# The second w3 tile as a split product, and a new order of the first loads

## What was changed

`WHOLE` goes from 2 to 1: only tile 0 is multiplied whole. Tile 1 is loaded in one transfer behind all four pieces of w_out, cast on ScalarE behind the casts of the pieces, subtracted on VectorE ahead of the fourth piece, and multiplied as three split products ahead of the first burst, in the order high by high, low by high, high by low. The pieces move ahead in ScalarE's queue, SyncE's loads of chunk 0 and what follows start when the third piece has landed instead of the second, `half_masks` moves behind the casts, and the transposes of the table of k come behind the third piece. The numbers of the semaphore waits follow.

```diff
-WHOLE = 2
+WHOLE = 1
...
-    OWN = WHOLE + 1
+    OWN = 3
...
-        sp.wait_ge(s_st[1], 16)
+        sp.wait_ge(s_st[2], 16)
         load_krT(0)
         load_kr(0)
...
         start_w3_half(0, 0)
         start_piece(0)
-        start_w3_half(1, 0)
         start_piece(1)
         start_w3_half(0, 1)
-        start_w3_half(1, 1)
         start_piece(2)
         start_piece(3)
+        act.dma_start(w3_raw[:, 1, :, :], moe_w3t[1]).then_inc(s_w3[1], 16)
         act.wait_ge(s_y2, 1)
         nc.scalar.activation(first_cosine[:, :], half_pi[:, :], ACT.Sin, bias=half_pi[:, :], scale=-1.0)
-        half_masks()
         for i in range(NWO):
             piece(i)
+        w3t_high(1)
+        half_masks()
         act.wait_ge(s_tabT, 1)
...
         piece(0)
         piece(1)
         piece(2)
+        w3t_low(1)
+        piece(3)
         scale_k_dims(0)
         scale_r_dims(0)
-        piece(3)
         w34_low(0)
         w3t_low(2)
...
-            if i == 1:
+            if i == 2:
                 pe.wait_ge(s_pairs, 2)
                 pe.wait_ge(s_masks, 2)
...
+        pe.wait_ge(s_wth, 1)
+        pe.wait_ge(s_sth, NWO)
+        for t in range(NF):
+            w34_highs(1, t)
+        pe.wait_ge(s_wtl, 1)
+        for t in range(NF):
+            w34_low_high(1, t)
+        pe.wait_ge(s_stl, NWO)
+        for t in range(NF):
+            ins = w34_high_low(1, t)
+        ins.then_inc(s_w34, 1)
         first_burst()
-        for f in range(WHOLE, NF):
+        for f in range(2, NF):
```

More of the change, by code:

```diff
@@ L398, in _ @@
         load_v(0)
-        sp.dma_start(w3_raw[:, WHOLE, :, :], moe_w3t[WHOLE]).then_inc(s_w3[WHOLE], 16)
+        sp.dma_start(w3_raw[:, 2, :, :], moe_w3t[2]).then_inc(s_w3[2], 16)
         sp.dma_start(w3_fourth[:, :, :], moe_w3t[OWN]).then_inc(s_w3_own, 16)
@@ L584, in _ @@
         scale_k(1)
-        pool.wait_ge(s_wtl, 1)
+        pool.wait_ge(s_wtl, 2)
         times_u(1)
@@ L599, in _ @@
         decay_first(3)
-        pool.wait_ge(s_wtl, 4)
+        pool.wait_ge(s_wtl, 5)
         times_u(3)
@@ L696, in start_w3 @@
             else:
-                act.wait_ge(s_wtl, 1 if ft == OWN + 3 else ft - OWN - 1)
+                act.wait_ge(s_wtl, 2 if ft == OWN + 3 else ft - OWN)
             act.dma_start(w3_raw[:, w3_slot(ft), :, :], moe_w3t[ft]).then_inc(s_w3[w3_slot(ft)], 16)
@@ L1303, in w34_high_low @@
         def w34_high_low(ft, t):
-            return mm(p_acc[ft % KT][:, 0:DM], w3t_h[:, ft % 2, t, :], wo_l[:, t, :], start=False, stop=False)
+            return mm(p_acc[ft % KT][:, 0:DM], w3t_h[:, ft % 2, t, :], wo_l[:, t, :], start=False,
+                      stop=ft < 2 and t == NF - 1)
         def w34_low_high(ft, t):
-            return mm(p_acc[ft % KT][:, 0:DM], w3t_l[:, ft % 2, t, :], wo_h[:, t, :], start=False, stop=t == NF - 1)
+            return mm(p_acc[ft % KT][:, 0:DM], w3t_l[:, ft % 2, t, :], wo_h[:, t, :], start=False, stop=ft >= 2 and t == NF - 1)
         def w34_whole(ft, t):
@@ L1342, in _ @@
                 w34_highs(f, t)
-            if f == WHOLE + 1:
+            if f == 3:
                 burst(1, 0)
-            if f == WHOLE:
-                pe.wait_ge(s_stl, NWO)
             for t in range(NF):
                 w34_high_low(f, t)
-            if WHOLE + 2 <= f <= WHOLE + HC:
-                burst(f - WHOLE, f - WHOLE - 1)
+            if 4 <= f <= 5:
+                burst(f - 2, f - 3)
             pe.wait_ge(s_wtl, f - WHOLE + 1)
```

## The program it belongs to

```python
# attention: B, H, S, D = 4, 8, 768, 48, a recurrence over the tokens
for t in range(S):
    cur = np.einsum('bhd,bhe->bhde', u[None] * kt, vt)
    y[:, :, t] = np.einsum('bhd,bhde->bhe', rt, state + cur)
    state = w[None, :, :, None] * state + np.einsum('bhd,bhe->bhde', kt, vt)
x = y.transpose(0, 2, 1, 3).reshape(B * S, H * D)      # 3072 x 384
# first block: w1, w2 384x1024, w3 1024x1024, w_out 1024x384
x = ((x @ w1) * (x @ w2)) @ w3 @ w_out
# second block: w_in 384x2048, w_out 2048x384
h = x @ w_in
return (h * np.cos(h)) @ w_out2
```

## The kernel as it stood

| what | value |
|---|---|
| median of three runs | 789.76 us (789.26 to 791.92) |
| the profiled execution's own time | 789.46 us |
| its span | 788.0 us |
| PE (TensorE) busy | 782.1 us, 99% |
| DVE (VectorE) busy | 429.9 us, 55% |
| ACT (ScalarE) busy | 376.2 us, 48% |
| POOL (GpSimd) busy | 349.4 us, 44% |
| granted TensorE clock, mean | 0.999 |
| DMA | 57.32 MB, mean 73 GB/s |

### Its profile

One profiled execution on the slowest core, in us unless ns is written; L12 is line 12 of the kernel. 1 busy time (PEld: TensorE's weight loads), 2 busy tenths in 40 slices (PEclk: granted clock), 3 DMA queues, 4 the chain that ended last, 5 costly groups with the idle time before them and its releaser, 6 DMA issues.

```text
span 788.0 us, 15798 instructions
## 1 busy us (share of the span) xinstructions
PE 782.1 (99%) x6500; PEld 674.0 (86%) x6500; DVE 429.9 (55%) x639; ACT 376.2 (48%) x647; POOL 349.4 (44%) x278
## 2 busy tenths in 40 slices
PE   8999999999999999999999999999999999999998
PEld 6999999888998889998888888888888888888886
DVE  7987755444545433123388555546554554654553
ACT  4534222222222212223467667656665765665664
POOL 2647766565656652222134434324333442433432
PEclk9999999999999999999999999999999999999999
DMA  9775344342434321202221010000001001001001
GB/s 334 272 248 169 90 151 149 94 141 78 145 99 145 91 86 32 71 18 63 61 80 41 1 41 0 1 28 14 1 1 40 1 1 40 1 1 40 1 1 40
DMA packets 47594, 57.32 MB, mean 73 GB/s; under 512 B 21793, under 2 KB 34210, under 8 KB 47522
## 3 DMA queue, kind: packets, MB, share of 16 engines
q1 hardware_dynamic: 34898, 45.83, 18.0%
q10 hardware_dynamic: 12624, 10.49, 4.2%
HBM read 46.86 MB, written 9.44 MB: 71 GB/s over the span
## 4 chain that ended last, share of the span: by engine, by line
PE 95%; DMA 2%; POOL 1%; issue 1%; DVE 0%; ACT 0%; DVEq 0%; SPq 0%; POOLq 0%; ACTq 0%
PE p_h L1166 25%; PE p_acc L1166 12%; PE p_a L1166 12%; PE p_b L1166 12%; PE p_out L1388 8%; PE p_out L1385 8%; PE p_out L1384 8%; PE p_y L1206 2%; PE p_s L1190 2%; PE p_y L1202 1%; PE p_acc L1315 1%; DMA stage_a<-in_moe_w 1%; PE p_acc L1301 1%; PE p_acc L1304 1%; PE p_kv L1194 1%
## 5 line engine op out<-in xcount | busy, mean ns | idle before, releaser
L628 POOL TENSOR_TENSOR g_l<-g,g_h 128x512 fp32r<-128x512 f32 x96 | 149.9, 1561 | 241.6 <-ACT g_h L816 241.6
L492 POOL TENSOR_TENSOR g_l<-g,g_h 128x384 fp32r<-128x384 f32 (+1 forms) x56 | 71.2, 1272 | 133.2 <-ACT g_h L665 133.2
L1115 DVE TENSOR_TENSOR g<-angle,p_h 128x512 f32<-128x512 f32 x96 | 65.8, 686 | 109.1 <-ACT angle L825 109.1
L1385 PE MATMUL p_out<-g_h,wq_h 128*128 128x512 f32 x288 | 112.0, 389 | 0.0
L1166 PE MATMUL p_h<-y_h,wi_l 128*128 128x512 f32 x288 | 112.0, 389 | 0.0
L1166 PE MATMUL p_h<-y_l,wi_h 128*128 128x512 f32 x288 | 112.0, 389 | 0.0
L1166 PE MATMUL p_h<-y_h,wi_h 128*128 128x512 f32 x288 | 112.0, 389 | 0.0
L1384 PE MATMUL p_out<-g_h,wq_l 128*128 128x512 f32 x288 | 112.0, 389 | 0.0
L967 DVE TENSOR_TENSOR g<-g,p_b 128x384 f32<-128x384 f32 (+1 forms) x56 | 34.2, 610 | 112.6 <-PE p_b L1166 111.6
L816 ACT CAST g_h<-g 128x512 fp32r<-128x512 f32 x96 | 59.7, 622 | 67.4 <-PE p_out L1388 42.2
L660 ACT COPY g<-p_a 128x384 f32<-128x384 f32 (+1 forms) x56 | 29.4, 525 | 115.4 <-PE p_a L1166 113.5
(11 more groups left out here) (117 smaller groups left out, 1636.8 us busy)
## 6 DMA issues: line engine op xcount, KB each, us to landing
krT_raw<-in_kr_dims SPq DMA_DIRECT2D x24, 512.0 KB, 4.1
kr_raw<-in_kr_tokens SPq DMA_DIRECT2D x24, 384.0 KB, 5.0
v_raw<-in_v_tokens SPq DMA_DIRECT2D x24, 192.0 KB, 5.1
x_raw<-y_transposed SPq DMA_DIRECT2D x24, 192.0 KB, 2.5
out<-out_sb SPq DMA_DIRECT2D x17, 256.0 KB, 2.0
stage_b<-in_moe_w_in SPq DMA_DIRECT2D x8, 384.0 KB, 3.0
stage_b<-in_moe_w_out SPq DMA_DIRECT2D x8, 384.0 KB, 3.0
y_transposed<-yT ACTq DMA_DIRECT2D x24, 96.0 KB, 2.6
```

The source lines that it names most:

```text
L492: nc.gpsimd.tensor_tensor(g1_l[:, n % 2, cols], g1[:, n % 2, cols], g1_h[:, n % 2, cols].bitcast(F32), ALU.subtract).then_inc(s_gl, 1)
L628: nc.gpsimd.tensor_tensor(g2_l[:, par, :], g2[:, par, :], g2_h[:, par, :].bitcast(F32), ALU.subtract).then_inc(s_g2l, 1)
L1115: nc.vector.tensor_tensor(g2[:, n % 2, :], angle[:, n % 2, :], p_h[n % 4][:, :], ALU.mult).then_inc(s_g2, 1)
L1385: mm(bank[t][:, :], wq_h[:, f, cols], g2_h[:, f % 2, :], start=False, stop=False)
```

## On the chip

Change in run time: +0.34%.

The changed kernel takes 792.68 us (median of 9 runs, 791.68 to 793.5) against 789.64 us before (9 runs, 789.24 to 791.92): the ratio is 1.0034, with a 95% interval of 1.0025 to 1.0042. It is slower by about 3.0 us, outside the forecast range of 788.5 to 792.2 us. The profiled execution of the changed kernel has a span of 791.2 us, 3.2 us over the 788.0 us of before.

The account below looks back on a forecast made before the run. The prediction took TensorE to bound the kernel. Saved work of 0.75 us against added delays of 0.7, 0.1 and 0.3 us summed to about +0.4 us, giving 790.2 us, with a range of 788.5 to 792.2 us.

Parts of the forecast that it names:

- the sum of -0.75 + 0.7 + 0.1 + 0.3 us: Ahead of the first burst: TensorE work saved, idling for tile 1, subtraction lag and VectorE delay; about +0.4 us in all.
- TensorE bounds the kernel: Whole kernel: TensorE busy 782.1 of 788.0 us, so a shift in its first 25 us moves the end about as much.
- a split tile costs TensorE 4.4 us and saves 0.75 us: Second w3 tile on TensorE: three split products take about 4.4 us, replacing one whole fp32 product of 5.16 us.
- the first tile, forecast to end near 11.4 us: TensorE from 5.5 us: first tile 5.2 us, transposes 0.4 us and a short wait for the third piece, ending near 11.4 us.
- tile 1 lands at about 11.0 us and TensorE idles 0.7 us for it: Split tile's load, last in its queue: lands about 11.0 us, then a 1.05 us cast; TensorE idles about 0.7 us.
- the 12.1 us forecast: Split tile on TensorE: its first product starts near 12.1 us, after the cast.
- The 0.1 us for the subtraction: Split tile's subtraction on VectorE: takes 1.68 us and ends at 13.8 us, 0.1 us behind the first product.
- VectorE adds 0.3 us at chunk 0's scaling: VectorE up to the second burst: the subtraction lies ahead of chunk 0's scaling, close to the limit, adding 0.3 us.
- The slow side of the forecast: Split tile's load: sharing transfers with chunk 0 can hold the tile back by over 1 us, giving 792 us.

## Afterwards

### Why the prediction was wrong

The main cause: the tokens of attention chunk 1 (the k and r that GpSimd scales) land 3.6 us later (22.6 against 19.0 us), and GpSimd, then VectorE, then TensorE wait for them in turn; in the traces TensorE is 3.26 us late from 105 us to the end of attention at 315 us. Shown by putting the loads back: with the load of w3 tile 4 asked for at 17.1 us instead of 11.9 us (15.2 us before the change), and the split product kept, the kernel was 0.4 us over the kernel before, not 3.0 us; with only SyncE's loads released by the second piece again, and chunk 0's scalings on VectorE as slow as after the change, it was level with it (789.95 against 789.92 us). Moving tile 4's load forward in the kernel before, with no split tile at all, cost 1.1 us.

- The step that failed is the sum of -0.75 + 0.7 + 0.1 + 0.3 us. It ended at the first burst and put the loads behind it at nothing: it reasoned that the queue asks for the same bytes, and left out when they are asked for. Two issue times moved, and both follow from the diff: SyncE's whole list of loads starts one piece later (1.2 us for chunk 1's tokens), and tile 4's load, released by tile 0's product, goes 3.3 us sooner because that product now ends by itself near 11.8 us. The DMA engines were full, and the tokens took 2.4 us longer; with tile 4's load moved back they took 2.2 us less again (8.3 against 10.5 us). The missing term is about 2.6 us, the 3.0 us measured less the 0.4 us of the sum. The trace gives the same size: the tokens are 3.6 us later, there was about 1 us to spare, and VectorE's sum of chunk 1 started 2.63 us later.
- That TensorE bounds the kernel, so that a delay in its first 25 us reaches the end and nothing later absorbs it: nearly right for what it says, but most of the delay arose later. TensorE was 0.84 us late at 25 us (26.19 against 25.35 us, behind the second burst) and 3.97 us late at the start of the two blocks over all tokens (53.39 against 49.42 us). Of these, 0.7 us were absorbed by 105 us, and 3.26 us stayed.
- That a split tile costs TensorE 4.4 us and saves 0.75 us: the cost was right in size, about 4.5 us (11.88 to 16.35 us). The saving was not seen: the two tiles with the transposes took 10.9 us before (5.51 to 16.43 us) and 10.7 us after (5.65 to 16.35 us), because the first tile, forecast to end near 11.4 us, ended near 11.8 us.
- That tile 1 lands at about 11.0 us and TensorE idles 0.7 us for it: a little too dark. Its cast began at 10.78 us and its first product at 11.88 us instead of the 12.1 us forecast, right behind the first tile, so the wait was near nothing. The 0.1 us for the subtraction did not come either: it took 1.23 us, not 1.68 us, and ended at 13.09 us, before the second product needed it.
- That VectorE adds 0.3 us at chunk 0's scaling: the first burst came 0.55 us later, about the sum's 0.4 us, but by luck in part: the terms ahead of it were off in both directions, and two traces can differ by 0.6 us without a cause in the kernel. TensorE stood 0.57 us for the scalings, for a reason that was not seen: they fell beside GpSimd's work and took 1.51 us each instead of 0.7 us.
- The slow side of the forecast named sharing of transfers, but with tile 1 as its victim and 792 us as its price. The victim was the next chunk, whose data in the kernel before was taken up by GpSimd at 19.02 us, worked on until 22.76 us, and wanted by VectorE's sum at 23.71 us: about 1 us to spare.
- With both loads as they were, the kernel was 0.4 us slower than before (790.47 against 790.08 us, an interval that reaches from 0.2 us faster to 1.3 us slower). That is the size of the forecast's sum for TensorE and VectorE alone, but it can't be told from zero, and it does not confirm the sum's terms: in its trace the first burst came 1.07 us later than before (17.44 against 16.37 us). How much of that rest is due to the slow scalings stays open: the old order of VectorE's list was run only with the loads late, where the time was 0.6 us lower (792.05 against 792.68 us), not clear of the scatter, and TensorE waited 0.96 us for the fourth piece in exchange.

### What to carry to other kernels

When a change lets a product end sooner, list what its semaphore releases: an early prefetch that nobody needs yet is not free while the DMA engines are full. Here one of 512 KB made the load that was waited for next 1.4 to 2.2 us slower. Follow the sum past the place of the change to the first load with little time to spare on each engine, and put loads that are not urgent behind those that are. Where two delays meet in one engine's ordered list, undoing either may give back nearly everything, so their costs are not to be added.

### What was not expected of the hardware

The load of tile 4, asked for on ScalarE's queue at 11.87 us, landed at 11.87 + 8.1 = 20.0 us, ahead of the 384 KB asked for on SyncE's queue at 12.09 us, which landed at 22.6 us behind three transfers of 512 KB that SyncE had asked for from 10.58 us on. So the younger queue was served beside the longer one, not behind it. The Trainium skill, page "DMA: Bandwidth & Descriptors", section "Issuing engines are not separate DMA queues", says that transfers run on the same 16 DMA engines and interleave whichever engine began them; these traces agree, with 2.2 us more for the 384 KB than when tile 4's load alone was moved back (10.5 against 8.3 us).

A two-input VectorE instruction of 128x512 fp32, the scaling of a chunk's k, took 0.68 us at 21.26 us, while GpSimd stood, and 1.50 us at 28.23 us, beside GpSimd's own scaling of k, in the changed kernel. The Trainium skill, page "GPSIMD Engine Reference", section "Specifications", says that GpSimd shares its interfaces to SBUF with VectorE and contends with VectorE instructions that have two inputs in SBUF; the trace agrees, with those two numbers. It is not always VectorE that pays: before the change the same instruction took 0.68 us at 25.30 us, while GpSimd's scaling of k, from 25.32 us on, took 1.55 us instead of the 1.02 us of 19.02 us.
